# Fused attention and two layer pairs: a chunk's values and state in one TensorE block with the next chunk's keys and scores

## What was changed

Where a chunk's values and state increment were computed in one place and the scores and key transposes in another, TensorE now does values(s), state(s), keys(s+1), scores(s+1) one behind the other between an `up` and its `down`, for chunks 4 and on (chunk 3's scores and chunk 23's values stand alone). The queries get two buffers, the increment of the state goes to one of the `up` banks, and `h` has two slots for three. One half of y is copied by VectorE, the other by ScalarE. VectorE's early order and SyncE's order of transfers change. The last three accumulators are signalled and read one by one.

```diff
-HSLOT, GSLOT, STAGES = 3, 4, 7
+HSLOT, GSLOT, STAGES = 2, 4, 7
...
+EARLY = 3
...
-def begins(s):
-    return 4 * s - 6
-BEGUN = {begins(s): s for s in range(3, CHUNKS)}
+SCAN, SCALE, SCORES, VALUES, INPUT = -3, -2, 0, 4, 8
 def chunk_at(it, step):
-    return BEGUN.get(it - step)
+    s, rest = divmod(it - step + 6, 4)
+    return s if rest == 0 and EARLY <= s < CHUNKS else None
...
             load_weights(1, 0)
+            load_weights(1, 1)
             move_y(2)
             load_chunk(3)
             load_values(3)
-            load_weights(1, 1)
...
-                self.inc = banks[2][:, 0:PAIRS * HD].rearrange("p (a e) -> p a e", a=PAIRS)
+                self.inc = inc[:, 0:PAIRS * HD].rearrange("p (a e) -> p a e", a=PAIRS)
...
+        early = (Room(banks, bank_t, kk[:, :], qq[:, 0, :]),
+                 Room(acc_ps, acc_ps[2], h[:, 0, :], h[:, 1, :]),
+                 Room(banks, bank_t, kk[:, :], qq[:, 0, :]))
+        rooms = [Room(banks, up_ps[1], kk[:, :], qq[:, i, :]) for i in range(2)]
         def room_of(s):
+            return early[s] if s < EARLY else rooms[s % 2]
...
+            def att_keys(s):
+                room = room_of(s)
+                pe.wait_ge(qq_ready, s + 1)
+                wait(pe, state_ready, before(s))
+                wait(pe, kktok_ready, before(s))
+                for p in range(PAIRS):
+                    last = pe.transpose(room.t[:, p, :], room.kk[:, p, :], ident[:, :])
+                last.then_inc(kkT_done, 1)
+
             def att_scores(s):
                 room = room_of(s)
                 pe.wait_ge(qq_ready, s + 1)
-                wait(pe, y_ready, 2 * before(s))
+                for half in range(2):
+                    wait(pe, y_ready[half], before(s))
                 for p in range(PAIRS):
                     for row, bank in ((0, room.a), (HP, room.b)):
                         last = pe.matmul(bank[:, p, :], room.kk[row:row + HD, p, :],
                                          room.qq[row:row + HD, p, :], start=True, stop=True)
                 last.then_inc(score_done, 1)
-                wait(pe, state_ready, before(s))
-                for p in range(PAIRS):
-                    last = pe.transpose(room.t[:, p, :], room.kk[:, p, :], ident[:, :])
-                last.then_inc(kkT_done, 1)
...
+            def att_state(s, it=None):
+                room, slot = room_of(s), s % 2
                 pe.wait_ge(kktok_ready, s + 1)
+                if it is not None:
+
+                    pe.wait_ge(ghi_ready, it)
...
+                if (s := chunk_at(it - 1, VALUES)) is not None:
+                    pe.wait_ge(state_ready, s + 1)
...
+                    if it == LAST - 1:
+                        last.then_inc(acc_done, 1)
-                last.then_inc(down_done, 1)
+                if it < LAST - 1:
+                    last.then_inc(down_done, 1)
...
                 up(it)
-                if (s := chunk_at(it, 4)) is not None:
+                if (s := chunk_at(it, VALUES)) is not None:
                     att_values(s)
+                    att_state(s, it)
+                if (s := chunk_at(it, SCORES)) is not None:
+                    att_keys(s)
+                    att_scores(s)
                 if it >= LAG:
                     down(it - LAG)
-                if (s := chunk_at(it, 2)) is not None:
-                    att_scores(s)
...
# ScalarE: read_acc, and the order in an iteration
+                    if n == N1 + N2 - 1:
+                        act.wait_ge(acc_done, c + 1)
                     act.activation(res[:, c, wide], acc_ps[c][:, wide], ACT.Copy).then_inc(res_ready, 1)
...
-                if (s := chunk_at(it, 3)) is not None:
+                if (s := chunk_at(it, VALUES)) is not None:
+                    att_y(s, 0)
+                if (s := chunk_at(it, SCORES)) is not None:
                     att_kk_tok(s)
-                if (s := chunk_at(it, 4)) is not None:
-                    att_y(s)
...
# VectorE
+            def att_y(s):
+                slot, rows = s % 2, slice(HP, HP + HD)
+                dve.wait_ge(y_done, s + 1)
+                wait(dve, y_moved[slot], s // 2 * MOVES * Q)
+                dve.tensor_copy(Room.pairs(y[rows, slot, :]), room_of(s).b[rows, :, :]).then_inc(y_ready[1], 1)
 
...
-            for m in range(2):
-                split_weights(0, m)
+            att_mask(2)
             att_x(0)
-            att_mask(2)
-            for m in range(2, 4):
+            for m in range(4):
                 split_weights(0, m)
...
-                if (s := chunk_at(it, 3)) is not None:
+                if (s := chunk_at(it, VALUES)) is not None:
+                    att_y(s)
+                    att_state(s)
+                if (s := chunk_at(it, SCORES)) is not None:
+                    att_keep(s)
                     att_mask(s)
-                if (s := chunk_at(it, 5)) is not None:
-                    att_state(s)
-                if (s := chunk_at(it, 0)) is not None:
+                if (s := chunk_at(it, SCAN)) is not None:
                     att_scan(s)
-                if (s := chunk_at(it, 1)) is not None:
+                if (s := chunk_at(it, SCALE)) is not None:
                     att_scale(s)
-                if (s := chunk_at(it, 2)) is not None:
-                    att_keep(s)
```

More of the change, by code:

```diff
@@ L38 @@
 LAST = (N1 + N2) * MT
-X_AT = 8
+EARLY = 3
 def tile_of(s):
     return next(n for n in range(N1) if s < START[n + 1])
-def begins(s):
-    return 4 * s - 6
-BEGUN = {begins(s): s for s in range(3, CHUNKS)}
+SCAN, SCALE, SCORES, VALUES, INPUT = -3, -2, 0, 4, 8
 def chunk_at(it, step):
-    return BEGUN.get(it - step)
+    s, rest = divmod(it - step + 6, 4)
+    return s if rest == 0 and EARLY <= s < CHUNKS else None
 def build(nc, q, k, v, alpha, w1_in, w1_out, w2_in, w2_out, out):
@@ L88, in build @@
         x_in = att_in[:, :, 0:KD * TILE]
-        kk, qq = sb("kk", [P, W]), sb("qq", [P, W])
+        kk, qq = sb("kk", [P, W]), sb("qq", [P, 2, W])
         kk_tok = sb("kk_tok", [P, PAIRS, P])
@@ L108, in build, with __init__ @@
         class Room:
-            def __init__(self, banks, kk, qq):
+            def __init__(self, banks, inc, kk, qq):
                 self.a, self.b, self.t = (self.pairs(b[:, :]) for b in banks)
@@ L120, in pairs, with queries_before @@
                 return x.rearrange("p (a t) -> p a t", a=PAIRS)
-        room = Room((bank_a, bank_b, bank_t), kk[:, :], qq[:, :])
-        spare = Room(acc_ps, h[:, 0, :], h[:, 1, :])
+        banks = (bank_a, bank_b, bank_t)
+        early = (Room(banks, bank_t, kk[:, :], qq[:, 0, :]),
+                 Room(acc_ps, acc_ps[2], h[:, 0, :], h[:, 1, :]),
+                 Room(banks, bank_t, kk[:, :], qq[:, 0, :]))
+        rooms = [Room(banks, up_ps[1], kk[:, :], qq[:, i, :]) for i in range(2)]
         def room_of(s):
-            return spare if s == 1 else room
+            return early[s] if s < EARLY else rooms[s % 2]
         def before(s):
-            return (0, 0, 1)[s] if s < 3 else s
+            return (0, 0, 1)[s] if s < EARLY else s
+        def queries_before(s):
+            return before(s) if s <= EARLY else s - 1
         a_loaded, k_loaded, q_loaded, v_loaded = (
@@ L139, in build @@
         const_set, blank_set, ones_set = sem("const_set"), sem("blank_set"), sem("ones_set")
-        up_done, down_done, res_ready = sem("up_done"), sem("down_done"), sem("res_ready")
+        up_done, down_done, acc_done, res_ready = sem("up_done"), sem("down_done"), sem("acc_done"), sem("res_ready")
         h_ready, squared, ghi_ready, glo_ready = sem("h_ready"), sem("squared"), sem("ghi_ready"), sem("glo_ready")
@@ L151, in build @@
             sem("kept_ready"), sem("y_done"), sem("inc_done"), sem("state_ready"))
-        y_ready, xhi_ready, xlo_ready = sem("y_ready"), sem("xhi_ready"), sem("xlo_ready")
+        y_ready = [sem(f"y_ready{i}") for i in range(2)]
+        xhi_ready, xlo_ready = sem("xhi_ready"), sem("xlo_ready")
         x2hi_ready, x2lo_ready = sem("x2hi_ready"), sem("x2lo_ready")
@@ L208, in move_y @@
                 for half in range(2):
-                    sp.wait_ge(y_ready, 2 * s + half + 1)
+                    sp.wait_ge(y_ready[half], s + 1)
                     rows = slice(half * HP, half * HP + HD)
@@ L273, in _ @@
             load_chunk(5)
-            move_y(3)
-            load_values(5)
             load_weights(1, 6)
             load_weights(1, 7)
-            for s in range(6, CHUNKS + 2):
+            for s in range(6, CHUNKS + EARLY):
                 if s < CHUNKS:
                     load_chunk(s)
[L281 to L287, removed]
+                move_y(s - EARLY)
+                if s <= CHUNKS:
+                    load_values(s - 1)
+                if s % 4 == 0 and s >= 8:
+                    store_mid(s // 4 - 2)
             for c in range(WCH):
@@ L294, in _ @@
             load_mid(1)
-            for n in range(N1 - 1):
```

(33 more changed lines are left out.)

## The program it belongs to

```python
state = np.zeros((B, H, D, D))                       # B=4, H=8, S=768, D=48
for t in range(S):                                   # gated linear attention
    state = alpha[:, :, t, :, None] * state + np.einsum('bhd,bhe->bhde', k[:, :, t], v[:, :, t])
    y[:, :, t] = np.einsum('bhd,bhde->bhe', q[:, :, t], state)
x = y as [3072 tokens, 384]
h = x @ w_in;  x = (h * np.tanh(log1p(exp(h)))) @ w_out      # first layer pair, d_ff = 2048
h = np.maximum(x @ w2_in, 0.0);  out = (h * h) @ w2_out      # second layer pair
```

## Baseline

| what | value |
|---|---|
| time, median of 3 runs | 912.82 us (912.63 to 912.92) |
| profiled execution | 912.12 us, span 910.4 us |
| TensorE matmuls busy | 896.3 us (98%), 5340 instructions |
| VectorE busy | 386.2 us (42%) |
| ScalarE busy | 315.1 us (35%) |
| DMA, mean over the span | 61 GB/s |
| TensorE granted clock, 0 to 30 us / later | 0.94 / 1.00 of full speed |
| TensorE's one wait for a split second weight (`wout_lo`) | 1.8 us |

### Profiler output for the unedited kernel

How to read it: one execution, slowest core, us unless ns; L and a number is a source line. 1 busy time by engine, 2 the same in 40 slices (tenths; PEclk the granted TensorE clock), 3 DMA queues, 4 the chain that set the end, 5 groups by cost and what they waited for, 6 DMA issues and landing times.

```text
span 910.4 us, 13208 instructions
## 1 busy us (share of the span) xinstructions
PE 896.3 (98%) x5340; PEld 752.3 (83%) x5340; DVE 386.2 (42%) x669; ACT 315.1 (35%) x616; POOL 2.1 (0%) x11
## 2 busy tenths in 40 slices
PE   6999999999999999999999999999999999999998
PEld 6899988888888888888888888888888888888886
DVE  8766654344443444442233354343333343243332
ACT  3644343233323423332343434322322322322322
POOL 0000000000000000000000000000000000000000
PEclk9999999999999999999999999999999999999999
DMA  7743323212111212203041110100100200000000
GB/s 227 260 127 119 105 62 96 71 53 87 53 53 53 90 59 73 75 9 118 13 156 53 55 68 0 53 18 1 70 0 1 70 1 1 35 1 1 35 1 35
DMA packets 34316, 55.96 MB, mean 61 GB/s; under 512 B 3920, under 2 KB 22608, under 8 KB 34256
## 3 DMA queue, kind: packets, MB, share of 16 engines
q1 hardware_dynamic: 34256, 55.13, 18.9%
HBM read 40.96 MB, written 9.44 MB: 55 GB/s over the span
## 4 chain that ended last, share of the span: by engine, by line
PE 95%; DVE 2%; issue 1%; DMA 1%; SPq 1%; ACT 0%; ACTq 0%; DVEq 0%
PE acc_ps L383 43%; PE up_ps L365 14%; PE up_ps L366 14%; PE up_ps L367 14%; PE bank_a L342 2%; PE bank_a L319 2%; PE bank_a L336 2%; PE bank_t L324 1%; PE bank_t L350 1%; DMA stage<-w_out 1%; DVE kk L524 0%; DMA att_in<-alpha 0%; DVE win_lo L604 0%; SPq L214 0%; DVE qq L547 0%
## 5 line engine op out<-in xcount | busy, mean ns | idle before, releaser
L383 PE MATMUL acc_ps<-g_hi,wout_hi 128*128 128x512 f32 (+1 forms) x624 | 235.1, 377 | 1.8 <-DVE wout_lo L604 1.8
L365 PE MATMUL up_ps<-x_hi,win_hi 128*128 128x512 f32 (+1 forms) x624 | 234.9, 377 | 0.2 <-DVE x_lo L576 0.2
L366 PE MATMUL up_ps<-x_lo,win_hi 128*128 128x512 f32 (+1 forms) x624 | 232.6, 373 | 0.0
L367 PE MATMUL up_ps<-x_hi,win_lo 128*128 128x512 f32 (+1 forms) x624 | 232.6, 373 | 0.0
L383 PE MATMUL acc_ps<-g_hi,wout_lo 128*128 128x512 f32 (+1 forms) x624 | 232.6, 373 | 0.0
L383 PE MATMUL acc_ps<-g_lo,wout_hi 128*128 128x512 f32 (+1 forms) x624 | 232.6, 373 | 0.0
L588 DVE TENSOR_TENSOR g_lo<-h,g_hi 128x512 fp32r<-128x512 f32 (+1 forms) x208 | 134.4, 646 | 124.9 <-ACT g_hi L450 124.8
L582 DVE TENSOR_TENSOR h<-h 128x512 f32<-128x512 f32 x96 | 66.5, 692 | 243.4 <-ACT h L455 243.4
L448 ACT ACTIVATE h<-up_ps 128x512 f32<-128x512 f32 (+1 forms) x112 | 60.1, 537 | 274.5 <-PE up_ps L367 274.4
L455 ACT ACTIVATE h<-up_ps 128x512 f32<-128x512 f32 x96 | 57.4, 598 | 262.9 <-PE up_ps L367 262.9
L383 PEld LDWEIGHTS acc_ps<-g_hi,wout_hi 128*128 128x128 f32 x624 | 117.4, 188 | 23.6 <-DVE wout_lo L604 2.3
(11 more groups left out here) (71 smaller groups left out, 565.2 us busy)
## 6 DMA issues: line engine op xcount, KB each, us to landing
att_in<-alpha SPq DMA_DIRECT2D x24, 258.5 KB, 3.2
att_in<-k SPq DMA_DIRECT2D x24, 256.0 KB, 3.7
att_in<-q SPq DMA_DIRECT2D x24, 256.0 KB, 3.8
stage<-w_in SPq DMA_DIRECT2D x16, 384.0 KB, 5.3
stage<-w_out SPq DMA_DIRECT2D x16, 384.0 KB, 3.7
att_in<-v SPq DMA_DIRECT2D x24, 192.0 KB, 2.6
att_in<-mid_dram SPq DMA_DIRECT2D x6, 768.0 KB, 5.7
mid_dram<-res SPq DMA_DIRECT2D x5, 768.0 KB, 4.4
```

Source lines behind the costliest of these rows:

```text
L365: pe.matmul(bank, win_hi[:, c, w], x_hi[:, c, cols], start=(c == 0), stop=False)
L366: pe.matmul(bank, win_hi[:, c, w], x_lo[:, c, cols], start=False, stop=False)
L367: last = pe.matmul(bank, win_lo[:, c, w], x_hi[:, c, cols], start=False, stop=(c == KD - 1))
L383: last = pe.matmul(acc_ps[c][:, wide], a, b, start=(m == 0 and i == 0), stop=(m == MT - 1 and i == 2))
```

## A guess before measuring

TensorE, busy for 98% of the span, was taken to bound the kernel. Merged blocks +9 us, end -1.0 and start -2 summed to +6 us, so 919 us, range 911 to 923.

## Timing with the edit

Run time went up by 1.3%.

The change makes the kernel slower: 923.64 us (923.48 to 925.52, 4 runs) against 912.73 us (911.98 to 912.92, 4 runs), a ratio of 1.0126 with a 95% interval of 1.0114 to 1.0138. The profiled execution took 923.48 us, with a span of 921.8 us against 910.4.

A forecast was written before the change was run, and what follows sets the result against it.

The forecast's parts named there:

- The merged block: Merged attention block: 4.7 us above the spacing against 4.2, about 0.45 us lost in each of 20 blocks, +9 us.
- the keys can start at about 297.45: Merged block: keys wait for VectorE's half y copy from 296.45 us, about 0.59 us, then the state sum, 0.35 us.
- the keys and scores need the 1.51 us: Merged block, second half: from 297.45 keys and scores take 1.51 us, as between 286.48 and 287.99, ending at 298.96.
- one slow first matmul less: Merged block: about 0.1 us is lost on the slow first matmul behind each interruption; merging gets 0.1 us back.
- the case that I had held to be the strongest for a faster kernel: Entry and exit cost over 0.3 us, or state precedes y copy: 0.2 us gained per block, about 906 us; faster 0.18.
- The start: Kernel start: earlier mask and weight load ahead of the y moves remove the 1.8 us split-weights wait and more, -2 us.
- The end: Kernel end: two of three accumulator copies, 1.57 us together, move under the last matmuls, -1.0 us.

The follow-up runs named there:

- the reordered block: The changed kernel without the keys' wait for the state, its merged block in the order values, keys, state, scores: 910.12 us, 20.86 us per four iterations.

## Review

### Why the prediction was wrong

The direction was right, and so was the mechanism, keys that wait for the state inside the merged block. The size of that term was not: the wait and the work behind it took 0.33 us a block more than I had put down. I forecast 919 us, +6, and at most 923; it took 923.64, +10.9. The sum had three terms.

The merged block. I gave it 0.45 us more than the two blocks it replaces, +9 us for 20 of them (by its own rows, unrounded, it is 0.48 us and 9.6). It cost 0.78 us each: four iterations with one attention chunk in them went from 20.74 to 21.52 us, +15.6 us. This is the main cause of the slower kernel, and it is one wait. The next chunk's key transposes wait for the previous chunk's state, and TensorE stands still for 0.78 us in each block. With that wait alone taken away, which nothing needs any more since the increment no longer shares the transposes' bank, the kernel took 908.17 us in place of 923.64, and four iterations 20.71 us.

Two steps of that term failed. The first was "the keys can start at about 297.45", which is 1.32 us behind the start of the values' last matmul in the kernel before:

```profile
296.13 0.27 PE L342 MATMUL bank_a<-score,att_in 128*48 128x128 f32 x1
```

In the changed kernel they started 1.51 us behind it (282.46 to 283.97), 0.19 later. I had taken VectorE's copy of half of y to be as long as ScalarE's copy of the same shape, 0.59 us, and it took 0.69; the rest is small pieces, 0.03 us between copy and state, 0.04 more from the state's end to the transposes than I allowed (0.10 for 0.06), and 0.02 elsewhere. That the copy stood in the way at all was right: with both halves of y on ScalarE the kernel took 917.95 us, and the gap 0.51 us a block. The Trainium skill, "VectorE: DVE Perf Modes", section on the TRN2 errata, has the two engines apart in this direction: its table gives (120 + 512) cycles at 0.96 GHz, 658 ns, for VectorE from PSUM and (172 + 512) at 1.2 GHz, 570 ns, for ScalarE, as estimates; the rows have 694 and 590 ns, a difference of 0.10 us where the page's is 0.09.

The second was "the keys and scores need the 1.51 us". That was measured with the scores first. The merged block has the keys first, and there the same work took 1.65 us (283.97 to 285.62), 0.14 more. With the two swapped in the merged block, waits kept, the kernel took 914.02 us, and the gap got shorter by 0.34 us a block as well, since scores wait only for y. 0.19 and 0.14 make the 0.33 us by which the block was longer than my forecast of it (5.29 us for 4.96), 6.6 us over 20 blocks.

For the merging itself the sum had a gain of 0.1 us a block for one slow first matmul less, and by its way of counting 0.08 more for one entry less (0.31 us less the spacing of 0.23). Without the keys' wait, four iterations took 20.78 us with keys and scores put back behind the next `down`, in the same order, and 20.71 us merged: 0.07 us a block. The new order inside uses that up: with the old order in separate blocks it was 20.73 us, so merging gains 0.02 us, nothing to speak of. Entering the small matmuls and leaving them costs little by itself. What costs is, for most pairs, a change of the matmuls' form (rows by columns of their weights), and a merged block has as many of those: its transposes have the form of the wide matmuls, and they follow the increment where they could follow a wide matmul for nothing. So the case that I had held to be the strongest for a faster kernel fell, in both its halves: entry and exit cost no more than the 0.3 us I saw, and the y copy did hold the state.

The start. I gave it -2 us, from the 1.8 us wait for split weights and a little more. It gained 3.0, but that wait gave only 1.2 of them: it shrank to 0.6 us, and with the weight load put back it was 1.7 us again. The rest I had not looked at. With chunk 2's mask put back to its old place the span grew by 1.9 us, of which 0.7 is the wait for the mask and the rest a stretch in which the granted clock is 0.50, as it is in the kernel before. That the -2 came so near is luck.

The end. -1.0 us forecast, 1.2 gained: with the three accumulators read behind one signal again, the span was 1.3 us longer.

So +15.6 - 3.0 - 1.2 = +11.4 us of span, against +9 - 2 - 1 = +6. Start and end gave 1.2 us more than forecast, which hid some of what the merged block cost above its forecast.

The change has gains and a loss that have nothing to do with one another. Start and end alone on the kernel before gave 909.86 us, and the whole change without the keys' wait 908.17, the lowest median of all kernels here. Those two were run on different occasions and differ by 1.7 us, less than one kernel's runs do among themselves, so I call them equal; the first is 0.26% (0.17 to 0.36) below the kernel before, the second 0.47% (0.32 to 0.62).

### What to carry to other kernels

When two blocks of work on the engine that bounds the kernel are made one, list the semaphores that the second half waits for, and who sets each behind what: a wait that had two iterations of slack has none in the merged block, and what is left of its chain (copy, sum, signals) becomes idle time, 0.78 us a block here. Then ask of each wait whether its hazard still exists; here it had gone with the move to another bank, and the wait alone cost 15.5 us. Moving work to an idle engine is no gain when that engine's next instruction is the one that everybody waits for.

### What the runs showed of the hardware

The price of going from one small matmul to the next depends on the pair. From the keys' first transpose to a wide matmul it is 0.41 us, to the scores (48 rows by 128 columns) 0.53 to 0.59 us, to the increment (128 rows by 64 columns) 0.58 us, for the same four transposes. From a wide matmul to the transposes it is 0.23 us, the spacing of wide matmuls among themselves, and to the scores 0.31. The wide matmuls and the transposes have weights of the same form, 128 by 128. The Trainium skill, "TensorEngine Tiling (Array Packing)", in its key properties, says that changing the tiling mode drains TensorE; the 0.12 to 0.18 us more from full transposes to row-tiled scores than to a wide matmul agrees with that, and the reordered block, 0.15 us longer with no wait in it, does too. How the price comes about no run here shows.

TensorE's granted clock at the start is not the same in every execution of one program. In the kernel before it is 0.76 in the window from 22 to 24 us and 0.50 from 24 to 26, which is the 1.2 GHz level, while TensorE is busy with chunk 2's values; ahead of them it had been idle for 1.6 us. The windows of the kernel before, and then those of the version without the keys' wait (stretch, length, busy time of PE, PEld, DVE, ACT, POOL, then granted clock, DMA share, GB/s):

```profile
22.00:24.00 2.00, 1.76 (x22) 1.47 (x24) 1.54 (x4) 0.54 (x2) 0.00 (x0) 0.76 1.02 312
24.00:26.00 2.00, 2.00 (x30) 1.95 (x26) 0.00 (x0) 0.61 (x2) 0.00 (x0) 0.50 0.80 251
```

```profile
22.00:24.00 2.00, 2.00 (x21) 1.64 (x19) 2.00 (x5) 0.59 (x2) 0.00 (x0) 0.50 1.01 305
24.00:26.00 2.00, 2.00 (x30) 1.98 (x26) 0.28 (x1) 0.56 (x1) 0.00 (x0) 0.50 0.61 174
```

In the changed kernel's profile, idle for 0.85 us at the same place, it stays at 1.00, the 2.4 GHz level. But the version without the keys' wait, which has the same instructions there and was idle for the same 0.85 us, was profiled at half clock from 22 to 28 us. Its four times fall in two pairs: 907.19 and 907.28 us at a mean clock of 1.000 and 0.999, 909.05 and 909.23 at 0.996. So that fall costs 1.9 us; the shorter one of the kernel with the later mask costs 1.0 to 1.2. The mask's place goes with how often the clock falls: with the later mask none of 51 executions (47 of the kernel before beside the experiments, 4 of the changed kernel with the mask put back) had a mean clock above 0.998, with the earlier mask 35 of 70 had 0.999 or 1.000. Where in an execution the clock fell is known of the profiled ones alone. Medians of few runs carry 1 to 2 us of it. What decides it in one execution stays open.
